# Expert tiles fed by quarter rows, turned by VectorE, with weights loaded 32 partitions at a time

## The diff under test

A tile's x is gathered as quarter rows: partition 32 q + i holds quarter q of token i, one gather of 128 x 128 values for each tile. VectorE turns it in 32 x 32 blocks, and the relu values too; so the contraction runs over rows in another order, and each 512 KB block of expert weights goes to 32 partitions, four rows of 4 KB in each. The products are made in halves of the hidden columns; both products of a tile are issued in the same pass of a loop, one loop per expert. GpSimd issues a gather and a scatter for each tile. The split of the dense layer's weights begins when the expert tiles are done, shared by ScalarE and VectorE.

```diff
-                sp.dma_start(wslot[s][:, c, :], weights[NCH * src + c, :, :]).then_inc(w_loaded[s][c % FLIGHT], 16)
+                rows, dst = weights[NCH * src + c, :, :], wslot[s][:, c, :]
+                if src < E:
+                    half, q = KC * (c // KC), MT * (c % KC)
+                    rows, dst = rows.rearrange("(b i) f -> i b f", i=MT), wslot[s][q:q + MT, half:half + KC, :]
+                sp.dma_start(dst, rows).then_inc(w_loaded[s][c % FLIGHT], 16)
...
+            def block_of_tiles(k):
                 for j in range(CG):
+                    pool.wait_ge(xt_ready, CG * k + (j + 1))
+                    g.tensor_copy(gidx_now[:, j:j + 1], gidx[:, bass.ds(k + 1, 1), j:j + 1].rearrange("p o q -> p (o q)"))\
+                        .then_inc(gidx_copied, 1)
+                    pool.wait_ge(gidx_copied, CG * k + (j + 1))
+                    pool.sem_inc(gidx_taken, 1)
+                    pool.indirect_dma_start(xg[:, j, :], None, xq,
+                                            bass.IndirectOffsetOnAxis(ap=gidx_now[:, j:j + 1].bitcast(U32), axis=0))\
+                        .then_inc(gathered[j], 16)
+                    pool.wait_ge(gathered[(j + 2) % CG], 16 * (k + (1 if j < 2 else 2)))
+                    pool.sem_inc(x_ready, 1)
...
             with act.Fori(1, ntiles) as n:
-                copy_block(n + 1)
-                relu(n)
-                copy_xT(n + 1)
+                relu(n, 0)
                 copy_y(n)
-                copy_hT(n)
+                relu(n, 1)
...
+            with dve.Fori(0, last_tile) as n:
+                turn_hidden(n, 0)
+                take_x(n + 1)
+                turn_hidden(n, 1)
+                turn_x(n + 1)
...
             for e in range(E):
                 weights_wait(pe, e, 0)
-                tile(first[e], e, e - 1 if e else None)
-                weights_wait(pe, e, 1)
-                with pe.If(first[e] + 1 < first[e + 1]):
-                    with pe.Fori(first[e] + 1, first[e + 1]) as n:
-                        tile(n, e, e)
+                with pe.Fori(first[e], first[e + 1]) as n:
+                    first_product(n, e, 0)
+                    first_product(n, e, 1)
+                    weights_wait(pe, e, 1)
+                    second_product(n, e, 0)
+                    second_product(n, e, 1)
+                expert_read()
```

More of the change, by code:

```diff
@@ L69 @@
 VTOK = 8
-EARLY = 5
-SPLIT = {5: 5, 7: 6, 8: 7}
+WIN_SLOT = 3
+WIN_LOW = {2: 5, 3: 6, 5: 7}
+WOUT_HIGH = {2: 2, 4: 3, 6: 4, 8: 5, 10: 6, 11: 7}
+WOUT_LOW = {4: 2, 6: 3, 8: 4, 10: 5, 11: 6, 13: 7}
 FAR = 4096.0
@@ L167, in build @@
         slot1h = at("slot_one_hot", o + 4000, [P, NT, P], BF16)
-        xg = at("x_sorted", b, [P, NBLK, DM])
+        xg = at("x_sorted", b, [P, CG, P])
+        x_now = at("x_one_tile", b + 2 * KB, [P, P])
         c = b + 37 * KB + 512
[L172 to L175, removed]
+        xTt = at("xT_tile", c, [P, KC, MT])
+        hid = [at(f"hidden{u}", c + (1 + u) * KB // 2, [P, P]) for u in range(2)]
+        hT = [at(f"hidden_T{u}", c + (3 + u) * KB // 2, [P, KC, MT]) for u in range(2)]
         y_out = at("y_out", c + 4 * KB + 512, [P, CG, P])
@@ L191, in build @@
         gate = small("gate", [P, NT])
-        idx = small("token_of_slot", [P, NBLK], I32)
+        idx = small("token_of_slot", [P, NBLK])
+        gidx = small("quarter_of_slot", [P, NBLK + 1, CG], I32)
+        gidx_now = small("quarter_of_slot_now", [P, CG], I32)
         idx4 = small("row_of_slot", [P, NBLK, CG], I32)
@@ L209, in build @@
         vs_ps = [x[0:NB, 3 * P:4 * P] for x in x_ps]
-        rank_ps, idx_ps, idx4_ps = bank[6], bank[4], bank[2]
-        xb_ps, h_ps, ht_ps, y_ps = bank[0], bank[1], bank[3], bank[5]
+        rank_ps, idx_ps, gidx_ps, idx4_ps = bank[6], bank[4], bank[0], bank[2]
+        h_ps, y_ps = (bank[1], bank[3]), bank[5]
         k_loaded = [sem(f"k_loaded{s}") for s in range(3)]
@@ L241, in build @@
         idx4_spread, idx4_ready, idx_copied = sem("idx4_spread"), sem("idx4_ready"), sem("idx_copied")
+        gidx_spread, gidx_ready, gidx_copied, gidx_taken = (sem("gidx_spread"), sem("gidx_ready"), sem("gidx_copied"),
+                                                            sem("gidx_taken"))
         w_loaded = [[sem(f"w_loaded{s}_{h}") for h in range(FLIGHT)] for s in range(SLOTS)]
         gathered = [sem(f"gathered{s}") for s in range(4)]
-        blocks_ready, block_copied = sem("blocks_ready"), sem("block_copied")
-        t1_ready, xt_ready = sem("t1_ready"), sem("xt_ready")
-        h_ready, relu_done, t2_ready, ht_ready = sem("h_ready"), sem("relu_done"), sem("t2_ready"), sem("ht_ready")
+        x_ready, x_taken, xt_ready = sem("x_ready"), sem("x_taken"), sem("xt_ready")
+        h_ready = [sem(f"h_ready{u}") for u in range(2)]
+        relu_done = [sem(f"relu_done{u}") for u in range(2)]
+        ht_ready = [sem(f"ht_ready{u}") for u in range(2)]
         y_ready, y_copied, y_free, y_all = sem("y_ready"), sem("y_copied"), sem("y_free"), sem("y_all")
@@ L250, in build @@
         expert_done = sem("expert_done")
-        win_hi_done, win_lo_done = sem("win_hi_done"), sem("win_lo_done")
+        win_hi_done, win_hi_act, win_lo_done = sem("win_hi_done"), sem("win_hi_act"), sem("win_lo_done")
         wout_hi_done, wout_lo_done = sem("wout_hi_done"), sem("wout_lo_done")
@@ L264, in build @@
         from_one = [tile_out, hs_done, h2_ready, g_done, glo_done, ghi_done, red_done, o_ready, sin_done, turn_done,
-                    block_copied, t1_ready, xt_ready, h_ready, relu_done, t2_ready, ht_ready, y_ready, y_copied,
+                    y_ready, y_copied,
                     *o_copied, *o_stored]
@@ L495, in routing_constants @@
                 chain(g.memset(quarter[:, :], 0.25))
+                chain(g.memset(gidx[:, NBLK, :], 0))
                 g.memset(halfpi[:, :], float(np.pi / 2)).then_inc(consts_ready, 1)
@@ L519, in _ @@
             pool.wait_ge(x_stored, 16 * XSTORES)
[L520 to L528, removed]
+            pool.wait_ge(gidx_ready, 1)
+            xq = xd.rearrange("t (q f) -> (t q) f", q=CG)
+            for j in range(CG):
+                pool.indirect_dma_start(xg[:, j, :], None, xq,
+                                        bass.IndirectOffsetOnAxis(ap=gidx[:, 0, j:j + 1].bitcast(U32), axis=0))\
+                    .then_inc(gathered[j], 16)
+            for j in range(2):
+                pool.wait_ge(gathered[j], 16)
+                pool.sem_inc(x_ready, 1)
             pool.wait_ge(base_ready, 2)
@@ L534, in _ @@
             pool.wait_ge(zero_stored, 16 * (NT // 2))
-            def scatter_block(k):
+            def block_of_tiles(k):
                 for j in range(CG):
+                    pool.wait_ge(xt_ready, CG * k + (j + 1))
[3 more added lines that the diff above has]
+                    pool.sem_inc(gidx_taken, 1)
+                    pool.indirect_dma_start(xg[:, j, :], None, xq,
+                                            bass.IndirectOffsetOnAxis(ap=gidx_now[:, j:j + 1].bitcast(U32), axis=0))\
+                        .then_inc(gathered[j], 16)
+                    pool.wait_ge(gathered[(j + 2) % CG], 16 * (k + (1 if j < 2 else 2)))
+                    pool.sem_inc(x_ready, 1)
                     ge(pool, y_stored[j], 16 * k)
@@ L548, in scatter_block @@
                                             y_out[:, j, :], None).then_inc(y_stored[j], 16)
-            scatter_block(0)
+            block_of_tiles(0)
             with pool.Fori(1, nblocks) as k:
-                scatter_block(k)
+                block_of_tiles(k)
             for j in range(CG):
                 pool.wait_ge(y_stored[j], 16 * nblocks)
+                pool.wait_ge(gathered[j], 16 * (nblocks + 1))
             pool.sem_inc(y_all, 1)
@@ L608, in _, with relu @@
             sc.activation(gsum[:, :, :], gex[:, :, :], ACT.Exp).then_inc(gate_exp_done, 1)
[L610 to L629, removed]
+            def relu(n, u):
+                act.wait_ge(h_ready[u], n + 1)
+                sc.activation(hid[u][:, :], h_ps[u][:, 0:P], ACT.Relu).then_inc(relu_done[u], 1)
             def copy_y(n):
@@ L637, in copy_y @@
                     .then_inc(y_copied, 1)
[L639 to L644, removed]
             act.wait_ge(inblk_ready, 1)
@@ L649, in _ @@
             ntiles = act.value_load(base[0:1, E:E + 1], min_val=E, max_val=MAXT)
[L650 to L655, removed]
+            for u in range(2):
+                relu(0, u)
             with act.Fori(1, ntiles) as n:
-                copy_block(n + 1)
-                relu(n)
-                copy_xT(n + 1)
+                relu(n, 0)
                 copy_y(n)
-                copy_hT(n)
+                relu(n, 1)
             copy_y(ntiles)
@@ L664, in _, with win_high, wout_high @@
             act.sem_inc(y_copied, CG - 1)
+            def win_high(c):
+                chunk_wait(act, WIN_SLOT, 1, c)
```

(93 more changed lines are left out.)

## The computation

```python
def _moe_ref(x, w_skip, w_gate, w1, w2):          # x 1536x512, 8 experts, w1 512x1024, w2 1024x512
    do_compute = x @ w_skip > 0
    xc = x[do_compute]
    logits = xc @ w_gate
    e_idx = np.argmax(logits, axis=1)
    ...
    for e in range(E):
        h = np.maximum(xc[mask] @ w1[e], 0.0)
        y[mask] = gate_w[mask, None] * (h @ w2[e])
    out[do_compute] = xc + y

def _moe2_ref(x, w_in, w_out):                    # w_in 512x2048, w_out 2048x512
    h = x @ w_in
    g = h * np.cos(h)
    return g @ w_out
```

## Baseline

| | |
|---|---|
| time, median of 3 | 521.6 us (521.13 to 522.67) |
| the profiled execution: its time, its span | 521.56 us, 519.8 us |
| TensorE busy, VectorE, ScalarE, GpSimd | 88%, 56%, 41%, 15% |
| first product of the first tile starts | 116.5 us |
| last second product ends | 225.3 us |
| transfer engines busy, 156 to 170, 170 to 180, 180 to 190 us | 1.02, 0.71, 0.56 |
| the three scatters behind the last product start | 226.6, 230.3, 232.3 us |
| longest waits of TensorE between tiles, for nothing that the profile shows | 4.35 us before 192.8, 2.75 us before 217.6 |

### One profiled run, no edit

One profiled execution on the slowest core, in us unless ns is written; L12 is line 12 of the kernel. 1 busy time (PEld: TensorE's weight loads), 2 busy tenths in 40 slices (PEclk: granted clock), 3 DMA queues, 4 the chain that ended last, 5 costly groups with the idle time before them and its releaser, 6 DMA issues.

```text
span 519.8 us, 10988 instructions
## 1 busy us (share of the span) xinstructions
PE 458.9 (88%) x4241; PEld 363.7 (70%) x4241; DVE 289.8 (56%) x706; ACT 211.7 (41%) x450; POOL 79.5 (15%) x161
## 2 busy tenths in 40 slices
PE   0788999358899969695999999999999999999996
PEld 0566777354567646494778888888888888888884
DVE  2798685500000005564488877576677677665664
ACT  0467657102333423202354444444544544444443
POOL 5455321035142213140000000000000000000000
PEclk9999789568999988987999999999999999999999
DMA  9979879999999689817000000033000002000002
GB/s 220 229 234 242 276 212 361 386 396 365 313 378 404 251 279 380 301 63 243 3 0 0 2 0 2 0 122 121 1 0 2 1 1 81 1 0 0 1 0 82
DMA packets 36143, 77.36 MB, mean 149 GB/s; under 512 B 4416, under 2 KB 15680, under 8 KB 36096
## 3 DMA queue, kind: packets, MB, share of 16 engines
q1 hardware_dynamic: 32800, 69.89, 40.4%
q0 software_dynamic: 1760, 4.98, 3.0%
q10 hardware_dynamic: 1536, 1.84, 1.1%
HBM read 65.95 MB, written 10.75 MB: 148 GB/s over the span
## 4 chain that ended last, share of the span: by engine, by line
PE 49%; DVE 2%; issue 1%; DMA 1%; ACT 1%; POOL 1%; POOLq 0%; ACTq 0%; DVEq 0%
PE bank L1137 16%; PE bank L1138 16%; PE bank L1139 16%; PE bank L1237 1%; DMA y_stage<-y_tokens 1%; DVE reduced L969 1%; DVE reduced L972 1%; POOL y_tokens L547 1%; DMA y_tokens<-y_out,row_of_slot_now 0%; ACT h_copy L691 0%; ACT turns L688 0%; DVE reduced L975 0%; DVE x_tile L946 0%; DVE gT_lo L984 0%; POOL row_of_slot_now L540 0%
## 5 line engine op out<-in xcount | busy, mean ns | idle before, releaser
L1137 PE MATMUL bank<-x2T,win_hi 128*128 128x512 f32 x192 | 76.4, 398 | 1.4 <-DVE x2T L952 1.4
L1137 PE MATMUL bank<-wout_hi,gT_hi 128*128 128x512 f32 x192 | 75.0, 391 | 2.9 <-DVE gT_lo L984 2.9
L1138 PE MATMUL bank<-x2T,win_hi 128*128 128x512 f32 x192 | 75.5, 393 | 0.0
L1139 PE MATMUL bank<-x2T,win_lo 128*128 128x512 f32 x192 | 75.4, 393 | 0.0
L1139 PE MATMUL bank<-wout_hi,gT_lo 128*128 128x512 f32 x192 | 74.8, 389 | 0.0
L1138 PE MATMUL bank<-wout_lo,gT_hi 128*128 128x512 f32 x192 | 74.8, 389 | 0.0
L695 ACT ACTIVATE turns<-reduced,half_pi 128x512 f32<-128x512 f32 x48 | 34.8, 724 | 73.9 <-DVE reduced L975 73.9
L688 ACT ACTIVATE turns<-bank,quarter 128x512 f32<-128x512 f32 x48 | 33.0, 688 | 71.1 <-PE bank L1139 71.1
L914 DVE CAST win_hi<-w_slot 128x1024 fp32r<-128x1024 f32 x8 | 5.5, 692 | 94.7 <-PE bank L1202 94.2
L965 DVE TENSOR_SCALAR turns<-turns 128x512 f32<-128x512 f32 x48 | 20.5, 426 | 60.4 <-ACT turns L688 60.4
L567 ACT ACTIVATE prob<-neg_scores,neg_max 128x120 f32<-128x120 f32 x96 | 30.0, 384 | 38.3 <-DVE neg_max L761 38.3
(11 more groups left out here) (152 smaller groups left out, 683.9 us busy)
## 6 DMA issues: line engine op xcount, KB each, us to landing
w_slot<-weights SPq DMA_DIRECT2D x80, 512.0 KB, 7.1
k_padded<-k_T SPq DMA_DIRECT2D x8, 384.0 KB, 6.1
v_tok<-v_pairs SPq DMA_DIRECT2D x8, 384.0 KB, 8.4
v_window<-v_pairs SPq DMA_DIRECT2D x8, 384.0 KB, 4.6
y_tokens<-zeros SPq DMA_DIRECT2D x6, 512.0 KB, 7.7
x_tile<-x_plain SPq DMA_DIRECT2D x12, 256.0 KB, 4.5
out<-out_stage SPq DMA_DIRECT2D x12, 256.0 KB, 2.1
q<-q_T SPq DMA_DIRECT2D x7, 384.0 KB, 7.3
```

Source lines behind the costliest of these rows:

```text
L1137: te.matmul(out_ap, a[0], b[0], start=start, stop=False)
L1138: te.matmul(out_ap, a[0], b[1], start=False, stop=False)
L1139: return te.matmul(out_ap, a[1], b[0], start=False, stop=stop)
```

## Expected

The slower of weight transfers and TensorE's tiles bounds the experts: 64 blocks take 147 us, other traffic some 20, so the last product ends near 243 us against 225.3; with longer tail, less small gains, +16 us: 537 us, range 503 to 547.

## Measured

The edit cost 6.8% of the run time.

The changed kernel takes 556.29 us (median of 4 runs, 552.29 to 559.86); the kernel before, on the same chips, 521.37 us (4 runs, 516.83 to 522.67). The ratio is 1.068, 95% interval 1.059 to 1.078. The profiled execution spans 554.6 us against 519.8 us, so 34.8 us are to be found.

The account below looks back on a forecast made before the run.

Parts of the forecast that it names:

- The main cause, as forecast: Expert weight transfers: each 512 KB block to 32 partitions takes 2.3 us instead of 1.31, at about 228 GB/s.
- the term for the other traffic: Transfers during the expert stage: traffic other than the 64 weight blocks adds some 20 us to their 147 us.
- the late product: End of the experts: the last expert's product ends near 243 us, against 225.3 before.
- the tail: GpSimd's work behind the last expert tile: it grows by about 4 us.
- small gains "at the end": End of the kernel: unspecified small gains, taken off the late product and longer tail to give +16 us.
- The gain on TensorE: Expert tiles: turning x and relu values leaves TensorE; a tile takes about 3.9 us, or 4.1 at GpSimd's pace, for 4.7.
- The way to the faster side: Expert transfers: four blocks in flight cover all partitions near 400 GB/s; kernel about 504 us; chance of faster by over 0.3% 0.38.

## Looking back

### Why the prediction was wrong

The prediction said slower, 537 us with 503 to 547 as its range, and gave slower a chance of 0.58. The kernel takes 556.3 us: the direction and the mechanism hold, the size does not.

**The main cause, as forecast: weights sent to 32 partitions at a time.** The expert weights' 512 KB blocks were forecast to slow from 1.31 us each to 2.3 and to bound the stage. With the transfers put back to 128 partitions, and all else of the change kept, the kernel took 495.3 us instead of 556.3; with the low transfers alone in the kernel before it took 574.3 us instead of 518.4. Forty blocks were sent in 103.2 us in the changed kernel, 58.8 us with full height put back, and TensorE waited 28.1 us for the last two experts' weights. With 64 partitions for each block forty of them took 102.4 us and the kernel 557.4, so 64 were no better than 32. That agrees with the Trainium skill, "SBUF — State Buffer", Door 1: The DMA port swizzle, by which partitions 0 to 63 reach the same 8 of 16 ports as 0 to 31. The Trainium skill has about 218 GB/s there as the ceiling for 8 ports. The forty blocks alone moved at 203 GB/s here (512 KB in 2.58 us), below it; with the other traffic of that stretch it was 229.

**The step that failed: the term for the other traffic.** The sum said that 64 blocks at 2.3 us take 147 us, and other traffic some 20 more, so that the last expert's weights land near 238 us, 167 us after the first block goes out at 70.9, and the last product ends near 243. Measured, the first block goes out at 67.6 us, and the last product, which waits for the weights, starts at 248.96 us and ends at 252.6: about 181 us. The rate that the forecast took, 228 GB/s, held: all transfers together moved 229 GB/s over the forty blocks and 237 over the 181 us. But in these 181 us the engines moved 43.0 MB, of which the 64 blocks are 33.6. The other 9.4 MB took what 147 us leave of it, an estimated 34 us, where the sum had 20 without a row for it. Those 14 us, less an earlier start (3.3 us) and a shorter last product (1.4 us), put the product's end 9.6 us later than forecast, half of the 19 us that the forecast missed.

**A gain was taken off that did not come.** The sum had 17.7 us for the late product and 4 us for the tail, and then about 6 us less for small gains "at the end", for which no row stood. TensorE waited 28.1 us for weights ahead of the last two experts' products, so a faster tile could only lengthen that wait. This is the next 6 us.

**The tail was forecast 4 us longer and is 7.5 us longer.** GpSimd's extra gathers in it were right: of the two steps between the last three scatters the first went from 3.67 to 5.81 us and the second from 2.04 to 4.06. What was left out is that the last scatter now lands while the dense layer's weights are moving, in 5.79 us instead of 2.25. With full height put back, SyncE has sent the last of those weights by 200.8 us, the last scatter starts at 207.7, and it lands in 2.25 us again.

**The gain on TensorE was right in kind.** A tile was forecast at 3.9 us, or 4.1 at GpSimd's pace, for 4.7. It took 3.78 us at best, and GpSimd's pace (a scatter every 4.06 to 4.08 us in the middle of the changed kernel) where tiles follow each other for long. The way to the faster side was forecast at 504 us, if four blocks in flight covered all partitions and kept near 400 GB/s. They did not: in the changed kernel, with four in flight, a block took 2.58 us. With full height all transfers together moved at 379 to 404 GB/s and the kernel took 495.3 us. So the change holds a gain of 4.5% and a loss of nearly 11%, and the loss decides.

**What stays open.** Why a transfer that follows one into the other half overlaps it so little: with neighbouring blocks sent to different halves of the partitions forty of them took 94.5 us instead of 103.2, 8% less, in a single run. The Trainium skill, "SBUF — State Buffer", Can I just issue two DMAs to hit both halves?, has a gain of 6% for two concurrent transfers; the run agrees in size, with blocks streamed four in flight. What inside the engines holds them together was not tried. Open is also how the low transfers cost 55.9 us in the kernel before: there the last product did not wait for weights, and TensorE's idle time between the first and the last expert product that ends for nothing the profile shows grew from 12.3 to 30.2 us.

### What to carry to other kernels

In these runs a transfer's rate depended on which partitions it wrote, with the same bytes and packets: load a slot in blocks that span all 128 partitions, and if a new layout needs other rows in each partition, change the order of the rows in the input or in memory rather than the height of the transfer. When a compute change brings a new transfer shape with it, time the two apart: here one gained 4.5% and the other cost 11%. The busy share of the transfer engines cannot show the difference; read the GB/s beside it, and the time that SyncE takes for the same number of blocks.

### What the runs showed of the hardware that was not expected

Packet size did not matter at this bound: with each partition's 16 KB read in one piece instead of four of 4 KB, forty blocks took 101.96 us instead of 103.20, in a single run.

TensorE's idle times of no shown cause grew with the slow transfers, at the same places of the program. TensorE's timeline of the changed kernel, and then of the one with full height:

```profile
141.46 3.23 PE L1226 MATMUL bank<-w_slot,hidden_T 128*32 128x128 f32 x58 [3.31 <-issue]
...
194.03 0.63 PE L1212 MATMUL bank<-w_slot,xT_tile 128*32 128x128 f32 x13 [3.47 <-issue]
...
203.14 1.28 PE L1212 MATMUL bank<-w_slot,xT_tile 128*32 128x128 f32 x18 [4.91 <-issue]
```

```profile
124.95 1.83 PE L1222 MATMUL bank<-w_slot,hidden_T 128*32 128x128 f32 x58 [1.17 <-issue]
...
173.12 0.63 PE L1208 MATMUL bank<-w_slot,xT_tile 128*32 128x128 f32 x13 [0.72 <-issue]
...
178.66 0.74 PE L1208 MATMUL bank<-w_slot,xT_tile 128*32 128x128 f32 x18 [1.35 <-issue]
```

The breaks fall after the same instruction of the loop (58, 13 and 18 products left), when an expert's code runs for the first time, and last 11.7 us in all against 3.2. In the changed kernel they lie ahead of the waits for weights, so they add nothing to its end by themselves. The page of the changed kernel lists a transfer queue of kind "instruction" with 27 packets on the same engines, so code that arrives late behind the weight blocks would explain them; that is argued, not shown.
